# A three-stage kernel on one core: the sigmoid gate by tanh, mixing products at other places in the step, and more blocks of 128 tokens

## The diff under test

Three things. (1) The gate is made as 0.5*tanh(x/2)+0.5: tanh on ScalarE in the eviction, times 0.5 plus 0.5 on GpSimd (`halve`), nothing on VectorE. (2) The units of mixing products are planned into two places of the step, two before ScalarE's eviction of the transposed weights ("A") and one before that of the outputs ("B"), where they all stood at the end of the step; GpSimd's products are put in the order C, A2, A3, B with the additions between; job X may start one step earlier, in place C, once the units that read what it overwrites are planned. (3) Batches 1 and 2 are cut into 128, 128, 128 and 192 tokens in place of three times 192, so that there are 17 blocks in place of 15.

```diff
 for _b in range(B):
-    if _b == 0:
+    if _b < B - 1:
         _cuts = [(0, 128, 0), (128, 256, 1), (256, 384, 2), (384, 576, 4)]
-    elif _b < B - 1:
-        _cuts = [(0, 192, 1), (192, 384, 2), (384, 576, 4)]
     else:
...
+def overwritten(q):
+    c = q % CPB
+    return [i for i, (b, t0, n, _) in enumerate(BLOCKS) if b == q // CPB - 1 and t0 < min((c + 1) * 128, S) + 1 and t0 + n >= c * 128]
...
-        todo.append(("X", q, 0, chunk_end(q) + 3))
+        todo.append(("X", q, 0, chunk_end(q) + 2))
...
-        if k < ready:
+        if k < ready or kind == "X" and k == ready and place != "C":
             return False
+        if kind == "X":
+            return all(mixed.get((i, w, c), k) < k for i in overwritten(at) for w, c in UNITS)
...
-        free = 3 if k < NSTEPS - SPB else 4 if k <= NSTEPS else 2 * DC
-        for i, (b, t0, n, q) in enumerate(BLOCKS):
+        for place, free in (("A", 2), ("B", 1)) if k <= NSTEPS else (("A", 2 * DC), ("B", 0)):
+            for i, (b, t0, n, q) in enumerate(BLOCKS):
...
-                    units.setdefault(k, []).append((i, w, c))
+                        units.setdefault((k, place), []).append((i, w, c))
...
-                nc.gpsimd.tensor_scalar(SG[:, fs[0]:fs[-1] + 1, 0:n], SG[:, fs[0]:fs[-1] + 1, 0:n], 1.0, None, ALU.add).then_inc(one_done, 1)
+                nc.gpsimd.tensor_scalar(sg, sg, 0.5, 0.5, ALU.mult, ALU.add).then_inc(sig_done, 1)
...
-                wait(pool, sig_done, i + 1)
+                wait(pool, sig_done, count_to("r", last_job("r", i)))
...
             for k in range(NSLOTS):
                 if 0 < k <= NSTEPS:
                     subtract(k - 1)
-                for place in PLACES: (squares, add_one, gate)
+                products(k, "C")
+                products(k, "A2")
                 if k - 2 in SEEN:
                     normalize(k - 2)
+                products(k, "A3")
+                for u in MIX_AT.get((k, "A"), []):
+                    add_mix(*u)
+                products(k, "B")
+                for u in MIX_AT.get((k, "B"), []):
+                    add_mix(*u)
                 if k - 1 in SEEN:
                     denominators(k - 1)
-                for i, w, c in MIX_AT.get(k, []):
-                    add_mix(i, w, c)
...
-                        nc.scalar.activation(SG[:, fs[0]:fs[-1] + 1, 0:n], got, ACT.Exp, scale=-1.0).then_inc(job_out, 1)
+                        nc.scalar.activation(SG[:, fs[0]:fs[-1] + 1, 0:n], got, ACT.Tanh, scale=0.5).then_inc(job_out, 1)
...
                 job_evicts(k, "A3")
+                for u in MIX_AT.get((k, "A"), []):
+                    mix_terms(*u)
                 if 0 < k <= NSTEPS:
                     turned_out(k - 1)
                 job_evicts(k, "B")
+                for u in MIX_AT.get((k, "B"), []):
+                    mix_terms(*u)
                 if 0 < k <= NSTEPS:
                     outputs_out(k - 1)
-                for i, w, c in MIX_AT.get(k, []):
-                    mix_terms(i, w, c)
...
-                    if r == 2:
+                    if r == 1:
                         reciprocals(n)
-                        sigmoids(n)
...
-            def sigmoids(k):
-                for i in range(NBLK):
-                    if OUT_AT[last_job("r", i)] + 1 == k:
-                        n = BLOCKS[i][2]
-                        wait(dve, one_done, count_to("r", last_job("r", i)))
-                        nc.vector.reciprocal(SG[:, :, 0:n], SG[:, :, 0:n]).then_inc(sig_done, 1)
```

More of the change, by code:

```diff
@@ L98 @@
 ENDS = {"A": 2, "B": 1, "C": 2}
+UNITS = [(w, c) for w in range(2) for c in range(DC)]
 KQ_FIRST = [(kind, g, 0) for g in range(2) for kind in "KQT"]
-UNITS = [(w, c) for w in range(2) for c in range(DC)]
 def schedule():
@@ L123, in schedule, with available @@
     todo.sort(key=lambda j: (rank[j[0]],))
-    def available(job, k):
+    def available(job, k, place):
         kind, at, x, ready = job
-        if k < ready:
+        if k < ready or kind == "X" and k == ready and place != "C":
             return False
+        if kind == "X":
+            return all(mixed.get((i, w, c), k) < k for i in overwritten(at) for w, c in UNITS)
         if kind in "kr":
@@ L148, in schedule @@
                 if started is None:
-                    job = next((j for j in todo if available(j, k)), None)
+                    job = next((j for j in todo if available(j, k, place)), None)
                     if job is None:
@@ L172, in schedule @@
                         scaled[job[1], job[2]] = at
-        free = 3 if k < NSTEPS - SPB else 4 if k <= NSTEPS else 2 * DC
-        for i, (b, t0, n, q) in enumerate(BLOCKS):
[L175 to L180, removed]
-                    units.setdefault(k, []).append((i, w, c))
-                    free -= 1
-            if any((i, w, c) not in mixed for w, c in UNITS):
-                break
+        for place, free in (("A", 2), ("B", 1)) if k <= NSTEPS else (("A", 2 * DC), ("B", 0)):
+            for i, (b, t0, n, q) in enumerate(BLOCKS):
+                for w, c in UNITS:
+                    if free and (i, w, c) not in mixed and drained.get(("X", q, 0), k + 1) <= k and all(
+                            finished.get((kind, i - 2, x), (k + 1, ""))[0] <= k
+                            for kind, total in ((("k", FC),) if w == 0 else (("r", DC),))
+                            for x in range(packed(i - 2, total)[1] if i > 1 else 0)):
+                        mixed[i, w, c] = k
+                        units.setdefault((k, place), []).append((i, w, c))
+                        free -= 1
+                if any((i, w, c) not in mixed for w, c in UNITS):
+                    break
         k += 1
@@ L194 @@
 OUT_AT.update((j, 0) for j in range(len(KQ_FIRST)))
-MIX_ORDER = [u for k in sorted(MIX_AT) for u in MIX_AT[k]]
+MIX_ORDER = [u for at in sorted(MIX_AT) for u in MIX_AT[at]]
 MIX_PLACE = {u: n for n, u in enumerate(MIX_ORDER)}
@@ L378, in build @@
         job_done, job_out = sem("job_done"), sem("job_out")
-        mt_done, mix_done, ksq_done, one_done, sig_done, x1_done = sem("mt_done"), sem("mix_done"), sem("ksq_done"), sem("one_done"), sem("sig_done"), sem("x1_done")
+        mt_done, mix_done, ksq_done, sig_done, x1_done = sem("mt_done"), sem("mix_done"), sem("ksq_done"), sem("sig_done"), sem("x1_done")
         w_in = [sem(f"w_in{i}") for i in range(WSLOTS)]
@@ L547, in squares, with halve @@
                 nc.gpsimd.tensor_tensor(ks, ks, ks, ALU.mult).then_inc(ksq_done, 1)
-            def add_one(j):
+            def halve(j):
                 _, i, _ = JOBS[j]
-                n = BLOCKS[i][2]
-                fs = slices_of(JOBS[j])
+                sg = SG[:, slices_of(JOBS[j])[0]:slices_of(JOBS[j])[-1] + 1, 0:BLOCKS[i][2]]
                 wait(pool, job_out, j + 1)
-                nc.gpsimd.tensor_scalar(SG[:, fs[0]:fs[-1] + 1, 0:n], SG[:, fs[0]:fs[-1] + 1, 0:n], 1.0, None, ALU.add).then_inc(one_done, 1)
+                nc.gpsimd.tensor_scalar(sg, sg, 0.5, 0.5, ALU.mult, ALU.add).then_inc(sig_done, 1)
             def gate(j):
@@ L563, in gate, with products @@
                 wait(pool, job_out, j + 1)
-                wait(pool, sig_done, i + 1)
+                wait(pool, sig_done, count_to("r", last_job("r", i)))
                 nc.gpsimd.tensor_tensor(x1, x1, SG[:, ds[0]:ds[-1] + 1, 0:n], ALU.mult).then_inc(x1_done, 1)
+            def products(k, place):
+                for j in EVICT.get((k, place), []):
+                    if JOBS[j][0] == "k":
+                        squares(j)
+                    if JOBS[j][0] == "r":
+                        halve(j)
+                    if JOBS[j][0] == "v":
+                        gate(j)
             for k in range(NSLOTS):
@@ L679, in job_evict @@
                     c = at % CPB
-                    for i, (_, t0, n, _) in enumerate(BLOCKS):
-                        if BLOCKS[i][0] == at // CPB - 1 and t0 < min((c + 1) * 128, S) + 1 and t0 + n >= c * 128:
-                            wait(act, mix_done, max(MIX_PLACE[i, w, d] for w, d in UNITS) + 1)
+                    for i in overwritten(at):
+                        wait(act, mix_done, max(MIX_PLACE[i, w, d] for w, d in UNITS) + 1)
                     if c < FULL:
@@ L856, in _ @@
                     reciprocals(k)
-                    sigmoids(k)
             count = [0]
```

## The computation

```python
scores = scale * q @ k.T                      # per head, 576 x 576
kth = 32nd largest of each row;  attn = softmax(where(scores >= kth, scores, -1e9))
x = attn @ v                                  # to [b, s, 512]

x_prev = x shifted by one token (zeros first)
xk = mu_k * x + (1 - mu_k) * x_prev
xr = mu_r * x + (1 - mu_r) * x_prev
k = maximum(xk @ w_k, 0);  v = k * k @ w_v    # 512 -> 1024 -> 512
r = 1 / (1 + exp(-(xr @ w_r)))
x = r * v

# then: expert of each token from x @ w_gate and x @ w_local,
# out[b, s] = p * (maximum(x[b, s] @ w1[e], 0) @ w2[e])
```

## The kernel as it stood

| | before |
|---|---|
| median of 3 runs, us | 1297.38 (1286.59 to 1297.42) |
| profiled execution, us | 1297.47 |
| its span, us | 1295.7 |
| TensorE busy, us (share of the span) | 1115.6 (86%) |
| VectorE busy, us | 822.6 (63%) |
| ScalarE busy, us | 591.4 (46%) |
| GpSimd busy, us | 432.0 (33%) |
| mean granted TensorE clock | 0.901 |

### Its profile

The page is one execution under the profiler, slowest core; times in us unless marked ns, Lnnn a source line. Parts: engine busy times, 40 slices in busy tenths (PEclk is TensorE's granted clock), DMA queues, the critical chain, the costliest instruction groups (busy, mean ns, idle before and its releaser), DMA issues.

```text
span 1295.7 us, 22155 instructions
## 1 busy us (share of the span) xinstructions
PE 1115.6 (86%) x8162; PEld 839.6 (65%) x8163; DVE 822.6 (63%) x1639; ACT 591.4 (46%) x1031; POOL 432.0 (33%) x486
## 2 busy tenths in 40 slices
PE   5768789898699978879889989788589999999996
PEld 3557688787578867768778878787444444444443
DVE  6999979999999999979989978212501000000000
ACT  3566656675666666666666655422011111111110
POOL 1234435444445544345444533422021111111111
PEclk7578779989889999879899969989689999999998
DMA  6700010100100111000000000001914441441010
GB/s 147 216 19 20 19 26 16 42 20 19 32 19 20 31 25 26 1 14 2 13 1 14 2 13 2 7 7 64 351 55 158 156 157 35 164 165 32 32 40 4
DMA packets 81737, 70.84 MB, mean 55 GB/s; under 512 B 61991, under 2 KB 61991, under 8 KB 81642
## 3 DMA queue, kind: packets, MB, share of 16 engines
q1 hardware_dynamic: 77586, 58.26, 14.5%
q0 software_dynamic: 4000, 11.28, 2.7%
q10 hardware_dynamic: 56, 0.02, 0.0%
HBM read 60.08 MB, written 11.27 MB: 55 GB/s over the span
## 4 chain that ended last, share of the span: by engine, by line
PE 64%; ACT 13%; DVE 10%; issue 5%; POOL 5%; SPq 1%; DMA 1%; ACTq 0%; POOLq 0%; DVEq 0%
PE SIX L1195 12%; PE PM L1089 11%; PE PM L1211 10%; PE PM L1086 8%; PE SIX L1041 7%; PE SIX L1027 4%; DVE TOP L820 4%; DVE BIG L830 4%; PE SIX L1012 4%; POOL BIG L511 3%; ACT BIG L632 3%; ACT BIG L644 2%; PE SIX L1211 2%; ACT MT L665 2%; ACT BIG L638 2%
## 5 line engine op out<-in xcount | busy, mean ns | idle before, releaser
L820 DVE MAX8 TOP<-BIG 128x8 f32<-128x576 f32 x576 | 406.2, 742 | 46.9 <-ACT BIG L638 46.8
L830 DVE MATCH_REPLACE8 BIG<-TOP,BIG 128x576 f32<-128x576 f32 x432 | 316.0, 736 | 0.0
L511 POOL TENSOR_TENSOR BIG<-BIG 128x576 f32<-128x576 f32 x144 | 200.0, 1410 | 99.2 <-ACT BIG L627 97.7
L1089 PE MATMUL PM<-XM,WMIX 128*128 128x192 f32 (+3 forms) x1440 | 228.1, 314 | 5.2 <-ACT XROW L705 3.0
L1089 PEld LDWEIGHTS PM<-XM,WMIX 128*128 128x128 f32 x1440 | 208.1, 201 | 11.0 <-ACT XROW L705 3.2
L960 DVE TENSOR_SCALAR WMIX<-SIX 128x512 f32<-128x512 f32 x22 | 15.2, 691 | 271.4 <-PE SIX L1195 271.4
L1195 PE MATMUL SIX<-BIG,WMIX 128*128 x352 | 161.5, 602 | 5.2 <-ACT WMIX L757 4.4
L1086 PE MATMUL PM<-KSQ,WMIX 128*128 128x192 f32 (+3 forms) x960 | 155.6, 320 | 9.3 <-ACT LG L709 5.7
L1027 PE MATMUL SIX<-C,BIG 128*128 128x128 f32 x576 | 97.9, 306 | 68.7 <-ACT BIG L632 67.3
L1086 PEld LDWEIGHTS PM<-KSQ,WMIX 128*128 128x128 f32 x960 | 142.4, 206 | 13.5 <-ACT LG L709 5.7
L1041 PE MATMUL SIX<-BIG 128*64 128x65 f32 x2880 | 116.7, 245 | 25.7 <-ACT BIG L644 25.7
(11 more groups left out here) (127 smaller groups left out, 1025.7 us busy)
## 6 DMA issues: line engine op xcount, KB each, us to landing
BIG<-in_moe_w SPq DMA_DIRECT2D x16, 2048.0 KB, 13.3
x_rows<-XROW SPq DMA_DIRECT2D x24, 192.0 KB, 2.1
BIG<-in_k SPq DMA_DIRECT2D x32, 128.0 KB, 2.5
BIG<-in_q SPq DMA_DIRECT2D x32, 128.0 KB, 2.6
BIG<-in_v SPq DMA_DIRECT2D x32, 128.0 KB, 2.4
WMIX<-in_moe_w_k SPq DMA_DIRECT2D x1, 2048.0 KB, 9.3
WMIX<-in_moe_w_v SPq DMA_DIRECT2D x1, 2048.0 KB, 17.0
WMIX<-in_moe_w_r SPq DMA_DIRECT2D x1, 1024.0 KB, 11.4
```

Of the source, the lines that this page charges most:

```text
L511: nc.gpsimd.tensor_tensor(P[:, t, :], SC[n % 3][:, t, :], P[:, t, :], ALU.subtract).then_inc(sub_done, 1)
L820: nc.vector.max(TOP[:, n % 2, t, 8 * r:8 * r + 8], src[:, t, :]).then_inc(top, 1)
L830: nc.vector.match_replace(WK[:, t, :], TOP[:, n % 2, t, 8 * r:8 * r + 8], src[:, t, :], NEG).then_inc(top, 1)
L1089: last = nc.tensor.matmul(o, (wk if kind == "k" else wr)[:, c, f * 128:(f + 1) * 128], XM[:, at % 2, "kr".index(kind), c, 0:n], start=(c = ...
```

## Forecast, written ahead of the run

The prediction took VectorE as never free, the bound in the 72 attention steps, with TensorE nearly catching up towards the end. Its sum was 1297 - 34 - 7 = 1256 us; it predicted 1257 us, between 1238 and 1282.

## On the chip

Faster: a run takes 3.6% less time than it did.

| | before | after |
|---|---|---|
| median, us | 1296.81 (1286.59 to 1297.42) | 1256.35 (1238.81 to 1257.64) |
| ratio, 95% interval | | 0.964 (0.954 to 0.974) |
| span of the profiled execution, us | 1295.7 | 1255.6 |
| TensorE / VectorE busy, us | 1115.6 / 822.6 | 1101.2 / 764.9 |
| ScalarE / GpSimd busy, us | 591.4 / 432.0 | 590.3 / 418.0 |

The kernel takes 40 us less: 27.2 us come from the steps, 12.4 us from the jobs left behind them (72.7 to 60.3 us), and 0.5 us from the rest. One thing is needed to read all times here: executions of one kernel differ by up to 20 us (1278.14 to 1298.10 before, over all its runs; 1238.81 us at a mean granted clock of 0.936 to 1257.64 at 0.918 after), as far as the profiles show by how long one stretch near the end of the steps runs at half clock, and both profiles shown, before and after, hold a long one (27.3 and 37.5 us).

What follows compares the result with a forecast made beforehand.

Steps and rivals of the forecast that it cites:

- 34 us from taking the gate's reciprocals off VectorE: In the 72 attention steps: of 49 us of gate reciprocals leaving VectorE, 34 us were counted as gained.
- 7 us from pauses behind the steps: Behind the steps: pauses of 4.12 and 2.50 us, read as GpSimd awaiting reciprocals, go; with earlier X, 7 us.
- 12 us and three times 7: Split of the steps' gain: 12 us before 350 us, 7 in each of the next three stretches of 150 us.
- where VectorE is the bound, they come off the path one for one: In the attention steps: gate reciprocals leaving VectorE shorten the path by their full time; 49 us stand inside the steps.
- The cost that was charged to the cuts: TensorE's shorter products cost 1.09 times as much per column: about 4.5 us more a batch, 9 us for two.
- Moving the mixing products, put at 0 to 5 us: In the steps: moving these products keeps ScalarE free for the next step's masks, counted as 0 to 5 us.
- The slower ending: On ScalarE: separate tanh and exp tables, over 50 us of loads, about 1315 us; chance of slower 0.07.

Runs made afterwards that it cites:

- run 16: Not a label of a run: a verb and a count, TensorE had run 16 products of 9 columns before the clock fell.

## Afterwards

### Why the number was right and most of its reasons were not

The prediction said 1257 us and the kernel took 1256.35. Its sum was 34 us from taking the gate's reciprocals off VectorE, which it held for the bound of the attention steps, and 7 us from pauses behind the steps that it blamed on the same reciprocals. (Its parts, 12 us and three times 7, make 33 and not 34.) Measured were 27.2 us in the steps and 12.4 us behind them. But the main cause is another part of the change.

**The main cause: what the change does to the order of TensorE's jobs, the new cuts above all.** With the cuts into 128 tokens alone the old kernel took 1263.6 us against 1288.45 beside it, ratio 0.983 (0.976 to 0.990); its executions took 1261.32 to 1266.4 us and those of the old kernel beside them 1278.71 to 1298.1, so the gain stands even against the fastest of these. With everything but the new gate it took 1246.49 us against 1294.56, ratio 0.965 (0.958 to 0.972), which is all of the change's 0.964. With the new gate alone it took 1282.7 us beside 1294.56, ratio 0.994 (0.989 to 0.999). A block of 192 tokens can start only when two chunks of its batch are through attention, one of 128 after the first; the planner then has jobs for steps that had few. From 200 to 600 us TensorE was busy for 352.7 us with the cuts against 344.9 before, its mean granted clock rose from 0.92 and 0.94 to 0.97 and 0.99, and steps 19 to 54 took 381.9 us in place of 391.9. The planner left 48.0 us of jobs behind the last step in place of 55.8, by its own costs. That the fuller steps and the clock carry the gain is read from these rows; no run changed one of them without the other. How the further 17 us between 1263.6 and 1246.49 divide over the plan of the mixing products, the order on GpSimd and the earlier X is not settled: X a step later (1256.57 us) and the mixing products at the step's end (1257.03 us) each left the changed kernel's median of 1256.35 where it was. Their profiled executions lack the long stretch at half clock near the end of the steps, though, and the changed kernel's one execution at a clock that high took 1238.81 us; among such executions either may be worth 17 to 18 us.

**The step that failed: "where VectorE is the bound, they come off the path one for one".** VectorE was busy for all of 150 us, and that was read as the bound. But an engine that is ahead is busy too, until its input runs out. The profile before could have told. This row of the page, ScalarE's masks, which need VectorE's result, waited 8.4 us for it in the whole kernel:

```profile
L627 ACT ACTIVATE BIG<-BIG,NB 128x576 f32<-128x576 f32 x144 | 102.9, 763 | 8.6 <-DVE NB L806 8.4
```

And the page's chain that ended last had little of VectorE:

```profile
PE 64%; ACT 13%; DVE 10%; issue 5%; POOL 5%; SPq 1%; DMA 1%; ACTq 0%; POOLq 0%; DVEq 0%
```

10% of 1295.7 us is 130 us, where VectorE was busy for 822.6. (GpSimd, when it scaled by the gate, waited 13.4 us more for the reciprocals.) With the reciprocals alone taken off VectorE, its share of the chain fell to 1%: the engines next to it were close behind and set the pace instead. VectorE's wait for scores grew from 46.8 to 73.8 us, step 54 came 11.4 us sooner (604.3 against 615.7 us), where the forecast had some 26 of its 33 us gained by 650 us, and the ratio was 0.994. In the changed kernel it waited 34.9 us up to 800 us at the denominators' reciprocals, against 3.5 before; moving those half a search later brought that wait to 15.6 us and left the time at 1256.4 us. By the medians the new gate gave nothing in the changed kernel, which took 1256.35 us with it and 1246.49 with the old one. It may be worth something once TensorE's jobs are well spread: in two executions without the long stretch at half clock, the changed kernel with those reciprocals later had reached step 54 at 597.6 us and the one with the old gate at 604.8, and they took 1239.18 and 1246.27 us. That is 7 us, not 34, from one execution of each.

**The pauses behind the steps were not the gate.** The prediction read 4.12 and 2.50 us in the chain as GpSimd waiting for a reciprocal. With the gate alone changed the 4.12 us stood there unchanged. In the trace before, GpSimd's instruction after that pause had waited 4.17 us for ScalarE's eviction of a product bank, which had waited for 32 products of TensorE (3.82 us); the reciprocal came only after it. And the stretch behind the steps measured 72.2 us against 72.7. The 12.4 us that the changed kernel lost there belong to the smaller rest of jobs: 5.0 us with the cuts alone (67.7 us), and with the rest of the plan and X, but the old gate, 11.2 us (61.5 us). Putting X a step later gave 5.4 us back (65.7 us).

**The cost that was charged to the cuts is not there.** The prediction charged the cuts with 9 us, because products of 128 columns cost 1.09 times as much per column as those of 192. That came from one row of the chain, 8 products of 192 columns in 1.30 us; other rows of 8 such products there take 1.50 and 1.57. Longer rows of products at full clock, 24 of 192 columns before and 64 of 128 columns after, cost the same, 0.905 ns for a column:

```profile
722.63 4.17 PE L1086 MATMUL PM<-KSQ,WMIX 128*128 128x192 f32 x24
```

```profile
802.39 7.41 PE L1089 MATMUL PM<-KSQ,WMIX 128*128 128x128 f32 x64
```

Even at 1.09 times, the 384 tokens of a batch that are cut anew would have cost 2.4 us and not 4.5 (80 products x 384 columns x 0.0765 ns). And what the order gave was far larger: the cuts alone won 25 us of median.

**Moving the mixing products, put at 0 to 5 us, is borne out by the medians alone** (1257.03 us with the products at the step's end again, against 1256.35). Among executions without the long stretch at half clock it may be 18 us (1257.3 against 1238.81), and that is open.

**The slower ending did not come.** The prediction's rival was that tanh and exp need different tables on ScalarE, so that the table would be loaded again and again. The profile after has one load, as before:

```profile
L685 ACT ACT_TABLE_LOAD x1 | 1.3, 1283 | 0.7 <-PEq L1301 0.7
```

The Trainium skill, page "ScalarE: Activation LUTs", section "Table sets: the hidden batching unit", lists exp and tanh in one set, so that a kernel with both needs one load; this trace agrees, at 1.3 us for it.

So the number held by luck: the cuts, which the prediction counted as a loss, gave about what the gate did not.

### What to carry to other kernels

A stretch in which an engine is never idle does not prove that it sets the pace: look at who waits for its results, at its share of the chain, and at how close the next engine is behind it. When jobs of a second stage fill the gaps of a first, price a change of their size by when each can first start and by what is left at the end, before its cost for each column. A wait that vanishes from one row is a gain only if the next engine's rows move too; here three waits of one engine traded places and the end stayed.

### What the runs showed of the hardware

Time at half clock can cost nearly in full. Near the end of the steps the changed kernel ran at a granted clock of 0.50 from 720 to 740 us, which is the 1.2 GHz level, with TensorE busy 20.00 of 20 us. Before the clock fell, at 712.5 us, TensorE had run products of 63 columns, had waited 1.72 us and run 16 products of 9 columns; it stayed at half clock for 37.5 us. In the execution at 1239.18 us, of the kernel that differs from it by the place of the small reciprocals, the same 20 us ran at 1.00 and the kernel ended 18 us sooner; of that, 16.2 us were gained from step 54 to step 72 (186.3 against 202.5 us), at a mean clock of 0.97 against 0.88. The kernel before has such a stretch too, of 27.3 us from 756.1 us on, which began while TensorE waited 3.40 us for an eviction; of it 760 to 780 us:

```profile
760.00:780.00 20.00, 20.00 (x119) 18.81 (x120) 12.39 (x25) 8.16 (x17) 5.41 (x7) 0.50 0.00 0
```

The Trainium skill, page "TensorE: Matmul & The Clock Gate", section "Part 1: The HAM clock gate", says that activity releases the lower clock. Here TensorE was busy without a break and stayed at it, so in this stretch the trace does not agree; why the stretch is long in some executions and short in others was not tried. In the first 200 us, products for nothing took away 44 us at half clock, took 21.9 us themselves, and moved the 18th step not at all (223.8 us in both); what the low clock costs there stays open.

On GpSimd the new gate's instruction, times 0.5 plus 0.5, was cheaper than the old "+1" on the same tile, 618 against 1496 ns; first the kernel before, then the same with the new gate alone:

```profile
L555 POOL TENSOR_SCALAR SG<-SG 128x512 f32<-128x512 f32 x6 | 9.0, 1496 | 12.3 <-ACT SG L699 12.3
```

```profile
L554 POOL TENSOR_SCALAR SG<-SG 128x512 f32<-128x512 f32 x6 | 3.7, 618 | 12.3 <-ACT SG L698 12.3
```

Products of few columns are no cheaper: in the kernel before, 16 products of 63 columns took 1.89 us and 16 of 128 columns 1.95, both at full clock.
